# Gated linear attention and two feed-forward layers on one core: units ordered chunk by chunk, first groups of two units, weight splits moved beside the first group

## The chip, the cores and the metric

The kernel runs on one core of one Trainium2 chip. The metric is the device time of one execution in microseconds (us), start to end on that core; a lower number is better. Of the kernel before there are three timed runs and one profiled execution. The engines are TensorE (PE, matrix products; its weight loads are PEld), VectorE (DVE), ScalarE (ACT), GpSimd (POOL) and SyncE (SP), which here only issues DMAs.

## The reference, cut to what matters

```python
def _attn_ref(q, k, v, f_logit):                 # batch 4, heads 8, seq 768, head_dim 48
    f = 1.0 / (1.0 + np.exp(-f_logit))
    state = np.zeros((B, H, D, D))
    for t in range(S):
        state = f[:, :, t, :, None] * state + np.einsum('bhd,bhe->bhde', k[:, :, t], v[:, :, t])
        y[:, :, t] = np.einsum('bhd,bhde->bhe', q[:, :, t], state)
    return y
...
x = np.ascontiguousarray(attn_out.transpose(0, 2, 1, 3)).reshape(B * S, H * D)    # 3072 x 384
h = x @ w_in                                      # 384 -> 2048
g = np.maximum(h, 0.0) + np.log1p(np.exp(-np.abs(h)))
x = g @ w_out                                     # 2048 -> 384
...
h = x @ w_in                                      # second layer, other weights
g = np.where(h >= 1, h, np.where(h <= -1, 0.0, (h + 1) ** 2 / 4.0))
return g @ w_out
```

## The kernel before, in words

**Attention.** A *unit* is 128 consecutive tokens of one batch, all eight heads; there are 24, six per batch (`CHUNKS`). The recurrence is computed in chunks: the products of the forget gates run along the unit in a scan, keys are multiplied by the running product and queries by its inverse, the score matrix inside the unit is masked, and what came before the unit enters through a `state` of 48x48 per head. A unit has four preparation stages (`prep`, s = 0 to 3: an exponential on ScalarE; plus one and four scans on VectorE, then the keys on POOL; logarithm and exponential on ScalarE; a Newton step on VectorE, then the queries on POOL) and four main stages (`main`: 0 transposes the keys and forms the scores on TensorE; 1 copies the keys, masks the scores and forms the unit's result from the old state and the scores, then the *increment* of the state from keys and values; 2 updates the state on VectorE and splits the result's high part on ScalarE; 3 splits its low part on VectorE). In the kernel before, units follow one another within a batch, so each needs the state of the unit just before it.

**Feed-forward.** Every operand is split in a high and a low part of a reduced-precision type, and each product is three matmuls (`three`). The tokens go through in *groups* of 2 to 4 units (`SIZES`, so 256 to 512 columns); each group takes 16 *slots*, one for each of the 16 slices (128 wide) of the hidden layer. In slot s TensorE does `up` of slice s (9 matmuls) and `down` of slice s-2 (9 matmuls); between the two the slice goes through ScalarE, VectorE (`gated`), ScalarE (`split_hi`) and VectorE (`split_lo`). The order on every engine is written out by hand: `body(g)` is one group, and `MAIN` and `PREP` set at which slots of the group before a unit's stages stand. All engines run in program order and wait on semaphores.

**Start.** The weights of a layer are 16 slices; each is loaded in `w_raw` (6 buffers, so slice m waits for the split of slice m-6), copied to `w_hi` on ScalarE, and its rest formed as `w_lo` on VectorE (two of them on POOL). `first_group` and `rest_of_first` write out the opening: attention of the first three units, and all 16 splits, before `body` begins.

## Time and profile before

| what | value |
|---|---|
| median of 3 runs (lowest, highest) | 954.64 us (952.54, 954.88) |
| the profiled execution, its time | 954.34 us |
| the profiled execution, its span (first to last instruction) | 952.6 us |
| busy: PE, DVE, ACT, POOL | 909.5, 538.1, 446.2, 84.6 us |
| TensorE clock granted, mean | 0.985 of 2.4 GHz |
| moved by DMA | 49.8 MB |

The profile is of one execution. A line number such as L464 is a line of the kernel before. Busy time of the pipelined matmuls overlaps with their successors', so the distance from one start to the next tells more than the duration of one. The time of the profiled execution is 1.7 us above its span.

### The profile page before, as it was taken

Reading aid. Unit: us, or ns where it says so; the run is one execution under the profiler, and the core shown is the slowest. Engines: PE = TensorE matmul, PEld = TensorE weight load, DVE = VectorE, ACT = ScalarE, POOL = GpSimd, SP = SyncE. Lnnn points to the kernel's source line nnn. Section 1 sums busy time; section 2 is a strip of 40 time slices with the busy share of each in tenths; the row PEclk is TensorE's granted clock in tenths of the full one; section 3 lists DMA queues with packets and bytes.
Section 4 is the critical chain, followed back from the end, with each engine's and each line's share of the span. In section 5 each row is a group of like instructions: output and inputs, shape, how many; then the busy total and the mean of one; then the engine's idle time right before and its main releaser. Section 6 shows DMA issues by size and latency. Waiting matters only on the chain.

```text
span 952.6 us, 14831 instructions
## 1 busy us (share of the span) xinstructions
PE 909.5 (95%) x5742; PEld 765.7 (80%) x5742; DVE 538.1 (56%) x925; ACT 446.2 (47%) x837; POOL 84.6 (9%) x66
## 2 busy tenths in 40 slices
PE   5569999899999999999999999999999999999996
PEld 3469999889778787877888888888888888888885
DVE  4965576665655656566435555455555554554543
ACT  3465666556554655565467743233323333332322
POOL 3321021211210111012000010000000000000000
PEclk8789999999999999999999999999999999999998
DMA  9631133223212132131012210020010200200001
GB/s 214 190 94 40 39 81 63 57 55 64 65 40 55 57 71 47 40 119 54 1 67 86 81 67 0 1 67 1 20 47 0 67 1 1 67 1 1 33 1 36
DMA packets 18811, 49.77 MB, mean 52 GB/s; under 512 B 1968, under 2 KB 3120, under 8 KB 18736
## 3 DMA queue, kind: packets, MB, share of 16 engines
q1 hardware_dynamic: 18736, 48.77, 19.5%
q8 instruction: 48, 0.79, 0.3%
q14 instruction: 27, 0.22, 0.1%
HBM read 39.32 MB, written 9.44 MB: 51 GB/s over the span
## 4 chain that ended last, share of the span: by engine, by line
PE 87%; DVE 6%; issue 3%; ACT 2%; DMA 2%; POOL 0%; SPq 0%; DVEq 0%; ACTq 0%; POOLq 0%
PE h_ps L464 13%; PE y_ps L464 13%; PE h_ps L466 13%; PE y_ps L466 13%; PE h_ps L465 13%; PE y_ps L465 13%; PE a_ps L521 2%; PE c_ps L534 2%; PE a_ps L554 2%; DVE dec L805 1%; DVE g_lo L786 1%; PE c_ps L541 1%; PE c_ps L547 1%; PE c_ps L511 1%; DMA w_raw<-w 1%
## 5 line engine op out<-in xcount | busy, mean ns | idle before, releaser
L786 DVE TENSOR_TENSOR g_lo<-gate,g_hi 128x512 fp32r<-128x512 f32 (+2 forms) x208 | 142.4, 685 | 337.8 <-ACT g_hi L648 337.8
L464 PE MATMUL h_ps<-x_hi,w_hi 128*128 128x512 f32 (+2 forms) x624 | 238.0, 381 | 8.9 <-DVE gate L770 7.2
L464 PE MATMUL y_ps<-g_hi,w_hi 128*128 128x512 f32 (+2 forms) x624 | 234.3, 376 | 9.0 <-DVE y_sb L792 4.7
L465 PE MATMUL h_ps<-x_lo,w_hi 128*128 128x512 f32 (+2 forms) x624 | 233.3, 374 | 0.0
L466 PE MATMUL h_ps<-x_hi,w_lo 128*128 128x512 f32 (+2 forms) x624 | 233.2, 374 | 0.0
L466 PE MATMUL y_ps<-g_hi,w_lo 128*128 128x512 f32 (+2 forms) x624 | 232.7, 373 | 0.0
L465 PE MATMUL y_ps<-g_lo,w_hi 128*128 128x512 f32 (+2 forms) x624 | 232.7, 373 | 0.0
L636 ACT ACTIVATE soft<-h_ps 128x512 f32<-128x512 f32 x96 | 57.4, 598 | 260.0 <-PE h_ps L466 260.0
L464 PEld LDWEIGHTS y_ps<-g_hi,w_hi 128*128 128x128 f32 x624 | 117.6, 188 | 32.5 <-DVE g_lo L786 13.7
L464 PEld LDWEIGHTS h_ps<-x_hi,w_hi 128*128 128x128 f32 x624 | 117.7, 189 | 31.6 <-DVE w_lo L867 7.7
L632 ACT ACTIVATE soft<-h_ps 128x512 f32<-128x512 f32 (+2 forms) x112 | 60.1, 536 | 166.5 <-PE h_ps L466 166.4
L466 PEld LDWEIGHTS h_ps<-x_hi,w_lo 128*128 128x128 f32 x624 | 117.7, 189 | 19.1
L465 PEld LDWEIGHTS y_ps<-g_lo,w_hi 128*128 128x128 f32 x624 | 117.6, 188 | 18.7
L466 PEld LDWEIGHTS y_ps<-g_hi,w_lo 128*128 128x128 f32 x624 | 117.5, 188 | 18.8
L465 PEld LDWEIGHTS h_ps<-x_lo,w_hi 128*128 128x128 f32 x624 | 117.8, 189 | 17.9
L648 ACT ACTIVATE g_hi<-gate 128x512 fp32r<-128x512 f32 (+2 forms) x208 | 122.2, 587 | 6.0 <-DVE gate L770 3.9
L770 DVE SCALAR_TENSOR_TENSOR gate<-h_ps,soft 128x512 f32<-128x512 f32 (+2 forms) x112 | 68.5, 612 | 0.7
L778 DVE SCALAR_TENSOR_TENSOR gate<-soft,h_ps 128x512 f32<-128x512 f32 x96 | 66.0, 687 | 3.3
L775 DVE SCALAR_TENSOR_TENSOR soft<-soft 128x512 f32<-128x512 f32 x96 | 65.7, 685 | 0.0
L634 ACT ACTIVATE soft<-soft 128x512 f32<-128x512 f32 (+2 forms) x112 | 64.0, 571 | 3.6
L641 ACT ACTIVATE soft<-soft 128x512 f32<-128x512 f32 (+2 forms) x112 | 62.2, 555 | 0.0
L440 POOL TENSOR_TENSOR qkf_sb<-qkf_sb,inv 112x512 f32<-112x512 f32 x24 | 36.2, 1509 | 239.7 <-DVE inv L820 239.7
(76 smaller groups left out, 660.9 us busy)
## 6 DMA issues: line engine op xcount, KB each, us to landing
qkf_sb<-qkf SPq DMA_DIRECT2D x48, 288.0 KB, 5.0
w_raw<-w SPq DMA_DIRECT2D x32, 384.0 KB, 5.3
v_sb<-v SPq DMA_DIRECT2D x24, 320.0 KB, 5.3
qkf_sb<-x_mid SPq DMA_DIRECT2D x6, 768.0 KB, 6.2
out<-y_sb SPq DMA_DIRECT2D x6, 768.0 KB, 3.9
x_mid<-y_sb SPq DMA_DIRECT2D x4, 768.0 KB, 4.0
x_mid<-y_sb SPq DMA_DIRECT2D x2, 576.0 KB, 3.4
x_mid<-y_sb SPq DMA_DIRECT2D x1, 384.0 KB, 2.8
```

What stands on the lines that cost most here:

```text
L464: nc.tensor.matmul(out_ap, hi1, hi2, start=start, stop=False, skip_group_check=True)
L465: nc.tensor.matmul(out_ap, hi1, lo2, start=False, stop=False, skip_group_check=True)
L466: return nc.tensor.matmul(out_ap, lo1, hi2, start=False, stop=stop, skip_group_check=True)
L632: nc.scalar.activation(s, h, ACT.Abs).then_inc(abs_done, 1)
L634: nc.scalar.activation(s, s, ACT.Exp, scale=-1.0).then_inc(exp_done, 1)
L636: nc.scalar.activation(s, h, ACT.Relu, bias=1.0).then_inc(abs_done, 1)
L641: nc.scalar.activation(s, s, ACT.Ln, bias=1.0).then_inc(soft_done, 1)
L648: nc.scalar.activation(g_hi[:, t % 2, 0:g.n], gate[:, t % 2, 0:g.n], ACT.Copy).then_inc(ghi_done, 1)
L770: nc.vector.scalar_tensor_tensor(out=gt, in0=h, scalar=0.0, in1=s, op0=ALU.max, op1=ALU.add).then_inc(g_done, 1)
L775: nc.vector.scalar_tensor_tensor(out=s, in0=s, scalar=2.0, in1=s, op0=ALU.min, op1=ALU.mult).then_inc(sq_done, 1)
L778: nc.vector.scalar_tensor_tensor(out=gt, in0=s, scalar=0.25, in1=h, op0=ALU.mult, op1=ALU.max).then_inc(g_done, 1)
L786: nc.vector.tensor_tensor(g_lo[:, t % 2, 0:g.n], gate[:, t % 2, 0:g.n], g_hi[:, t % 2, 0:g.n].bitcast(F32), ALU.subtract).then_inc(glo_don ...
```

## The change

Units are numbered chunk by chunk through the batches: unit u is of batch u % 4, so units 0 to 3 are the first chunks of the four batches, units 4 to 7 the second chunks, and each batch has a state of its own; a unit needs the state that was made four units earlier, units 0 to 3 need none and units 20 to 23 make none. The layer-0 groups are 2, 2, 4, 4, 4, 4, 4 units (before 3, 2, 3, 4, 4, 4, 4). Before the first `body` stand two units and the splits of slices 0 to 3; slices 4 to 15 are split inside the first group's slots, slice s+4 in slot s (three of them in slot 2), and of these the high parts of 5, 7, 9, 11, 13 and 15 are copied by VectorE. The loads of a unit are three (forget gates, queries with keys, values) with their own semaphores and padded by the host to 112 rows, so no memsets of the padding stand ahead. The increment of the state is eight matmuls of 64 (or 48) rows by 64 columns in place of four of 112 by 96; the state is updated by two VectorE instructions over 112x256 in place of four over 48x192. The output tiles of a group are copied and stored one by one (three DMAs in place of one), each with its own semaphore.

```diff
-SIZES = ((3, 2, 3, 4, 4, 4, 4), (4, 4, 4, 4, 4, 4), (4, 4, 4, 4, 4, 4), (4, 4, 4, 4, 4, 4))
+SIZES = ((2, 2, 4, 4, 4, 4, 4), (4, 4, 4, 4, 4, 4), (4, 4, 4, 4, 4, 4), (4, 4, 4, 4, 4, 4))
-MAIN = {2: (4, 9), 3: (3, 7, 11), 4: (2, 5, 9, 12)}
+MAIN = {2: (7, 12), 3: (3, 7, 11), 4: (0, 4, 8, 12)}
+EARLY_STAGES = (0, 1, 3, 4)
+EARLY_STAGES_PE = (0, 2, 3, 4)
...
+def batch(u):
+    return u % B
+def has_past(u):
+    return u >= B
+def has_future(u):
+    return u < UNITS - B
...
+        def first_splits(slot):
+            return range(slot + 4, min(slot + 5, FT)) if slot > 2 else range(EARLY, slot + 5)
+
+        def hi_on_dve(m):
+            return EARLY <= m < FT and m % 2 == 1
...
-            return m in (1, 4, 2 * FT - 2, 2 * FT - 1)
+            return m in (0, 1, 2, 2 * FT - 2, 2 * FT - 1)
...
+                load_f(0)
+                load_f(1)
+                load_qk(0)
+                load_qk(1)
+                load_v(0)
+                load_v(1)
+                for m in range(4):
+                    load_w(m)
+                load_unit(2)
+                for m in range(4, RAW):
+                    load_w(m)
+                for m in range(RAW, RAW + 3):
                     load_w(m)
                 unit_left(0)
                 load_unit(3)
+                load_w(RAW + 3)
+                unit_left(1)
+                load_unit(4)
+                for m in range(RAW + 4, FT):
                     load_w(m)
...
+                for k in range(KT):
+                    sp.wait_ge(y_ps_free[k], g.G + 2)
+                    sp.dma_start(to[:, k, g.token:g.token + g.n], y_sb[:, k, 0:g.n]).then_inc(y_sb_free, 16)
...
+            def increment(u):
+                a_ps, kt = banks(u)[0], k_tok_of(u)
+                for p in range(PAIRS):
+                    for a, cols in ((0, slice(0, 64)), (1, slice(64, ROWS))):
+                        h = 2 * p + a
+                        mm = nc.tensor.matmul(a_ps[cols, p * HEAD:(p + 1) * HEAD], kt[:, p, cols],
+                                              v_sb[:, u % RING, h * HEAD:(h + 1) * HEAD],
+                                              start=True, stop=True, skip_group_check=True)
+                mm.then_inc(kv_done, 1)
...
             def split_w(m):
                 if pool_splits(m):
                     return
-                dve.wait_ge(whi_done, m + 1)
+                if hi_on_dve(m):
+                    dve.wait_ge(w_in[m % RAW], 16 * (m // RAW + 1))
+                    nc.vector.tensor_copy(w_hi[:, m % FT, :], w_raw[:, m % RAW, :]).then_inc(whi_done_dve, 1)
+                    dve.wait_ge(whi_done_dve, hi_count(m, True))
+                else:
+                    dve.wait_ge(whi_done, hi_count(m, False))
```

The order of VectorE at the start of the first group, before the change (behind the attention of three units come splits of slices of weights in a row, two of gated and g_lo among them, until the steady alternation of gate and g_lo begins):

```order
L860 TENSOR_TENSOR x_lo<-c_ps,x_hi 128x3x128
L800 TENSOR_SCALAR inv<-inv 112x512
L805 SCALAR_TENSOR_TENSOR dec<-inv,cap 112x128 x4
L867 TENSOR_TENSOR w_lo<-w_raw,w_hi 128x768 x2
L770 SCALAR_TENSOR_TENSOR gate<-h_ps,soft 128x384
L786 TENSOR_TENSOR g_lo<-gate,g_hi 128x384
L815 TENSOR_TENSOR worst<-worst,dec 112x4
L817 SCALAR_TENSOR_TENSOR dec<-dec,inv 112x512
L820 SCALAR_TENSOR_TENSOR inv<-dec,inv 112x512
L867 TENSOR_TENSOR w_lo<-w_raw,w_hi 128x768 x5
L770 SCALAR_TENSOR_TENSOR gate<-h_ps,soft 128x384
L786 TENSOR_TENSOR g_lo<-gate,g_hi 128x384
```

And after the change, on VectorE, slots 2 and 3 of the first group (256 columns now):

```order
L811 SCALAR_TENSOR_TENSOR gate<-h_ps,soft 128x256
L929 TENSOR_TENSOR w_lo<-w_raw,w_hi 128x768
L925 CAST w_hi<-w_raw 128x768
L929 TENSOR_TENSOR w_lo<-w_raw,w_hi 128x768 x2
L827 TENSOR_TENSOR g_lo<-gate,g_hi 128x256
L811 SCALAR_TENSOR_TENSOR gate<-h_ps,soft 128x256
L925 CAST w_hi<-w_raw 128x768
L929 TENSOR_TENSOR w_lo<-w_raw,w_hi 128x768
L842 TENSOR_SCALAR inv<-inv 112x512
L861 SCALAR_TENSOR_TENSOR dec<-inv,cap 112x128 x3
L827 TENSOR_TENSOR g_lo<-gate,g_hi 128x256
L861 SCALAR_TENSOR_TENSOR dec<-inv,cap 112x128
```

The splits have moved from ahead of the slots into them, between a gate and its g_lo, and one of a unit's four scans has moved behind g_lo.

On TensorE a later unit's second main stage before the change, in which L534 brings in the state and L554 is the increment:

```order
L534 MATMUL c_ps<-qkf_sb,state 32x128 x12
L541 MATMUL c_ps<-scores,v_sb 32x128 x8
L547 MATMUL c_ps<-scores,v_sb 32x128 x8
L554 MATMUL a_ps<-v_sb,k_tok 112x96 x4
L464 MATMUL h_ps<-x_hi,w_hi 128x384
```

The same stage of unit 2 after the change:

```order
L547 MATMUL c_ps<-scores,v_sb 32x128 x8
L554 MATMUL c_ps<-scores,v_sb 32x128 x8
L564 MATMUL a_ps<-v_sb,k_tok 64x64
L564 MATMUL a_ps<-v_sb,k_tok 48x64
L564 MATMUL a_ps<-v_sb,k_tok 64x64
L564 MATMUL a_ps<-v_sb,k_tok 48x64
L564 MATMUL a_ps<-v_sb,k_tok 64x64
L564 MATMUL a_ps<-v_sb,k_tok 48x64
L564 MATMUL a_ps<-v_sb,k_tok 64x64
L564 MATMUL a_ps<-v_sb,k_tok 48x64
```

The twelve matmuls with the state are gone for this unit (units 4 and later keep them), and the increment has become eight narrower ones.

## Rows read from the trace of the kernel before

**Rows 1.** The granted clock and span of the core.

```profile
core 0: 952.6 us, clock 0.985
```

**Rows 2.** Stretches: us, busy time (and instructions) of each engine, clock, DMA share, GB/s.

```profile
0.00:59.36 59.36, 32.58 (x301) 23.12 (x301) 45.01 (x73) 27.39 (x45) 22.62 (x24) 0.84 0.77 199
59.36:116.91 57.55, 57.11 (x440) 55.39 (x441) 30.06 (x59) 33.17 (x73) 3.86 (x3) 0.96 0.16 33
116.91:169.46 52.55, 50.10 (x541) 47.24 (x539) 36.37 (x84) 34.48 (x86) 10.09 (x8) 1.00 0.30 65
...
240.89:491.41 250.52, 247.44 (x1850) 201.74 (x1851) 143.52 (x261) 140.44 (x253) 32.15 (x22) 1.00 0.21 52
491.41:556.82 65.41, 65.41 (x290) 53.77 (x289) 36.67 (x55) 47.61 (x80) 1.99 (x1) 1.00 0.27 85
556.82:945.31 388.49, 388.07 (x1710) 320.52 (x1708) 201.82 (x307) 120.76 (x218) 1.84 (x1) 1.00 0.07 23
```

**Rows 3.** Timeline (start, duration, idle before), ScalarE.

```profile
9.32 0.63 ACT L670 ACTIVATE inv<-qkf_sb 112x512 f32<-112x512 f32 x1 [7.23 <-DMA v_sb<-v]
```

**Rows 4.** Timeline, ScalarE and then TensorE, start of the stream.

```profile
56.56 0.84 ACT L661 ACTIVATE w_hi<-w_raw 128x768 fp32r<-128x768 f32 x1 [1.99 <-DMA w_raw<-w]
...
59.36 0.66 PE L464 MATMUL h_ps<-x_hi,w_hi 128*128 128x384 f32 x1 [5.39 <-DVE gate L770]
```

**Rows 5.** Stretches of the opening, columns as in Rows 2.

```profile
2.00:20.00 18.00, 11.14 (x30) 5.41 (x30) 7.07 (x16) 4.55 (x9) 6.70 (x12) 0.81 0.98 202
18.00:24.00 6.00, 4.71 (x86) 4.04 (x84) 4.25 (x7) 3.68 (x6) 2.65 (x2) 0.89 0.99 383
36.00:56.00 20.00, 12.53 (x125) 10.35 (x124) 18.69 (x33) 12.64 (x22) 4.51 (x2) 0.99 0.89 250
40.00:50.00 10.00, 6.31 (x60) 4.99 (x60) 9.82 (x18) 4.97 (x10) 1.92 (x1) 1.00 0.95 275
50.00:60.00 10.00, 4.00 (x20) 3.74 (x21) 7.92 (x12) 7.03 (x13) 4.52 (x1) 0.84 0.53 125
```

**Rows 6.** VectorE, groups by shape: count | busy us, mean ns | idle before.

```profile
L805 DVE TENSOR_TENSOR_SCAN dec<-inv,cap 112x128 f32<-112x128 f32 x96 | 41.7, 495 | 0.8
L867 DVE TENSOR_TENSOR w_lo<-w_raw,w_hi 128x768 fp32r<-128x768 f32 x28 | 29.3, 1068 | 0.6 <-ACT w_hi L661 0.6
...
L831 DVE TENSOR_TENSOR scores<-a_ps,causal 128x512 f32<-128x512 f32 x23 | 15.9, 691 | 16.8 <-PE b_ps L521 16.8
...
L800 DVE TENSOR_SCALAR inv<-inv 112x512 f32<-112x512 f32 x24 | 12.6, 526 | 7.7 <-ACT inv L670 7.5
...
L770 DVE SCALAR_TENSOR_TENSOR gate<-h_ps,soft 128x256 f32<-128x256 f32 x16 | 6.7, 420 | 0.1
```

**Rows 7.** ScalarE, groups by shape.

```profile
L634 ACT ACTIVATE soft<-soft 128x256 f32<-128x256 f32 x16 | 6.7, 418 | 0.5
```

**Rows 8.** Chain that ended last (start, us, what), a unit of attention.

```profile
121.28 0.12 PE y_ps L466
121.40 0.39 PE c_ps L511 x4
...
122.88 0.32 PE h_ps L464
...
125.22 0.79 PE c_ps L534 x24
...
126.88 0.32 PE h_ps L464
...
139.38 0.95 PE a_ps L554 x8
```

**Rows 9.** Timeline of the end, ScalarE and SyncE.

```profile
945.31 1.09 ACT L654 ACTIVATE y_sb<-y_ps 128x512 f32<-128x512 f32 x2 [3.17 <-PE y_ps L466]
...
946.42 0.38 SPq L375 DMA_DIRECT2D out<-y_sb  x1
```

**Rows 10.** POOL, one group.

```profile
L437 POOL TENSOR_TENSOR qkf_sb<-qkf_sb,dec 112x512 f32<-112x512 f32 x24 | 36.7, 1528 | 142.1 <-DVE dec L805 142.1
```

More of the change, by code:

```diff
@@ L91, with main_at @@
 MAIN_SLOT = make_slots()
-def main_at(g, slot):
+def main_at(g, slot, first=EARLY_STAGES):
     at = FT * g.index + slot
-    return [(u, at - m) for u, m in MAIN_SLOT.items() if 0 <= at - m < STAGES] if g.layer == 0 else []
+    if g.layer:
+        return []
+    stages = {u: first if u < 2 * FIRST else STAGES for u in MAIN_SLOT}
+    return [(u, stages[u].index(at - m)) for u, m in MAIN_SLOT.items() if at - m in stages[u]]
 def prep_at(g, slot):
@@ L539, in main @@
                         for j in range(4):
-                            h = 4 * tile + j
-                            nc.tensor.matmul(c_ps[HALF * j:HALF * (j + 1), t], v_sb[:, slot, h * D:h * D + HALF],
-                                             scores[:, h % 2, h // 2, :], start=False, stop=True, skip_group_check=True)
+                            pair, rows = 2 * tile + j // 2, slice(64 * (j % 2), 64 * (j % 2) + D)
+                            nc.tensor.matmul(c_ps[HALF * j:HALF * (j + 1), t], st[rows, pair, 0:HALF],
+                                             q[rows, pair, :], start=(tile == 0), stop=False, skip_group_check=True)
@@ new lines, in result @@
+                pe.wait_ge(v_in[u % RING], 16 * (u // RING + 1))
+                pe.wait_ge(masked, 2 * u + 2)
+                for tile in range(2):
+                    t = slice(tile * P, (tile + 1) * P)
+                    for j in range(4):
+                        h = 4 * tile + j
+                        nc.tensor.matmul(c_ps[HALF * j:HALF * (j + 1), t], v_sb[:, u % RING, h * HEAD:h * HEAD + HALF],
+                                         sc[:, h % 2, h // 2, :], start=(tile == 0 and not has_past(u)),
+                                         stop=True, skip_group_check=True)
@@ L564, in body, with main @@
+            def main(u, s):
+                if s == 0:
+                    turn_keys(u)
+                    score(u)
+                if s == 1:
+                    result(u)
+                    if has_future(u):
+                        increment(u)
             def body(g):
@@ L704, in body @@
                     of, t = (g, slot) if slot < FT else (nxt, slot - FT)
+                    for m in first_splits(slot) if g.G == 0 else ():
+                        split_w(m)
                     for u, s in main_at(g, slot):
@@ L752, in _ @@
             log(LAYER0[0], 1)
-            rest_of_first(prep, split_w)
             for g in FIRST_RUN:
@@ L893, in body @@
                     gated(of, t)
+                    for m in first_splits(slot) if g.G == 0 else ():
+                        split_w(m)
                     for u, s in main_at(g, slot):
@@ L971, in again @@
                 split_lo(g, 0)
[L973 to L976 removed]
+            dve.wait_ge(consts, 6)
+            prep(0, 1)
+            prep_end(0, 1)
+            keys(0)
+            prep(1, 1)
+            prep_end(1, 1)
+            keys(1)
+            prep(0, 3)
+            prep_end(0, 3)
+            queries(0)
+            prep(1, 3)
+            prep_end(1, 3)
+            queries(1)
+            main(0, 1)
+            main(1, 1)
+            main(0, 3)
+            main(1, 3)
+            split_w(3)
             gated(LAYER0[0], 0)
+            main(0, 2)
             split_lo(LAYER0[0], 0)
[L979 removed]
+            main(1, 2)
             for g in FIRST_RUN:
```

461 lines of the change are left out of this document (222 added, 239 removed).

## The prediction

> **What bounds the kernel now.** I read the clock and span first [rows 1], then cut the span at the group boundaries [rows 2], then looked at the opening [rows 3 to 5], and last at single durations [rows 6 to 10].
>
> The reader is to see two regimes. From 59.36 us on TensorE is the bound: in every stretch it is busy 95% or more, and a group of 512 columns without attention takes 65.41 us for 288 matmuls, 0.227 us each, with no gap [rows 2]. Ahead of 59.36 it is not: in that stretch TensorE is busy 32.6 us, VectorE 45.0 and DMA 0.77 of the time [rows 2]. The first exponential starts at 9.32 us after a wait for a load of a whole unit [rows 3]; the last slice's high part waits for its DMA until 56.56, and TensorE, after 5.39 us of waiting for the gate behind that split, starts its stream at 59.36 [rows 4]. So the change has about 59 us of opening to attack, plus what it takes off a unit on TensorE, where every us counts, since nothing hides it.
>
> **Step 1: until the first group's slots begin.** Now only the forget gates (0.23 MB a unit) must land before the first exponential, and no padding memsets precede the loads. In the kernel before a whole unit (0.9 MB) was there at 9.32 [rows 3]. I take 5 us (bounds: 4, and 8 if the small load gains little). From there the chain, in the times of [rows 3, 6, 7, 8]: two activations of 0.6 (6.2 us); four scans at 0.495 (8.2); keys 0.69 (8.9; this is the mask's row, which has the same 512 elements); the second unit's scans and keys 2.7 (11.6); the first unit's two Newton passes and queries, three times 0.69 (13.7); the same for the second (15.8); scores 1.1, which is 1.48 less the transposes' 0.39 (16.9); masks 1.4 (18.3); result 0.9 (19.2); high and low parts, 0.5 each (20.2); two `up` of 9 matmuls at 0.12 (22.4; 2.2 more if the clock is at the lower level); three activations of 0.4 and a gate 0.42 (24.0); two increments and two state updates, of which about 1.5 us show (25.5). The slots begin at about **25 us** (22 to 30), where the kernel before had its stream at 59.36 after three slots' `up`.
>
> **Step 2: the first group, 16 slots.** TensorE needs 288 x 0.12 = 34.6 us, plus units 2 and 3 without a past (1.48 + 0.88 + increment 0.5 = 2.9 each) and the main stages of unit 4 (3.7): 44 us. VectorE has more. By the rows: 16 gates at 0.42 and 16 g_lo of the same size, 13.5; 12 low parts at 1.07, 12.8; four units' plus-one and scans at 0.53 + 4 x 0.495, 10.0; three times two Newton passes at 0.69, 4.2; three pairs of masks at 1.37, 4.1; two state updates at 0.42 and two x_lo between 0.42 and 0.68, 2.0 [rows 6]. The six copies of 128x768 are not in the trace: nearest are the one-source instruction over 512 elements at 0.53 and the subtraction over the same 768 at 1.07; they have one source, so I take 0.6, 3.6 in all (bounds 3.2 and 6.4). Sum 50.2 us, 3.1 a slot, where TensorE's 18 matmuls take 2.2. They stand between a gate and its g_lo, and TensorE's `down` waits for that g_lo, so in slots 2 to 11 VectorE is the bound and nothing hides it. TensorE ends the group one `down` and the second half of unit 4 later, 3.3 us: 25 + 50.2 + 3.3 = **78.5 us**. If VectorE did not bind, 25 + 44 = 69. ScalarE (16 x 4 activations at about 0.4, six high parts and the units' shares, about 41 us) lies under it.
>
> Loads until slice 15: 16 slices of 128x768 words (0.39 MB) and five units of 112x1536 and 128x512 (0.95 MB), 11.0 MB. At 250 GB/s, the rate of the busy stretch 36 to 56 [rows 5], the last lands at 3 + 44 = 47 us; VectorE comes to slice 15 in slot 11 at about 58. At the opening's 202 GB/s it would be 57, at 383 it would be 32 [rows 5]. So the loads are just hidden at the middle rate; slices 9 and 10 may cost 1 or 2 us, and this cover goes below 200 GB/s.
>
> The Trainium skill ("SBUF — State Buffer", Who interferes with whom) says that a VectorE copy from SBUF to SBUF takes a port pair that it shares with GpSimd, and that the later of the two is blocked for the whole instruction. What this kernel's rows show of POOL beside VectorE is only what the means of [rows 6] hold of it. If each of the six copies waited for one whole POOL multiplication of 1.53 us [rows 10], the group would end 9.2 us later. By the rows I add nothing more: the means were taken with POOL at the same work, and it has only seven such instructions in this group.
>
> **Step 3: the groups behind.** A group with four units' main stages took 250.52 / 3 = 83.5 us [rows 2]; two of those twelve units had no increment (0.95 us, [rows 8]), so 84.1 with all. A unit thus costs (84.1 - 65.4) / 4 = 4.67, of which matmuls are 1.48 + 1.66 + 0.95 = 4.1 [rows 8]. The new increment is 16 instructions (each matmul of these counts twice, as L534's twelve are x24) of 64 columns: at the pace of L541 and L547, 32 instructions in 1.66 - 0.79 = 0.87, they take 0.44; at the pace of L554, 0.12 each, 1.9. They are narrow like the former, so I take 0.5, a gain of 0.45 a unit (bounds +0.5 and -0.95). Then: group 1 (256 columns, units 5 to 8): 34.6 + 4 x 3.65 = 49.2, plus waits; the same kind of group before had 52.55 - 34.6 - 11.35 = 6.6 of waits with three units, one of them without increment (4.1 + 4.1 + 3.15) [rows 2]; I take 8, so 57. Groups 2 and 3: 84.1 - 1.8 = 82.3 each. Group 4, one unit without increment: 81.8. Group 5, units 21 to 23 only and none with increment: 65.4 + 3 x 3.72 = 76.6. Group 6: 65.4. The second layer: 388.5, untouched [rows 2]. Sum 834.1.
>
> Output tiles one by one: a group with 512 columns and nothing else already shows no wait at its ends [rows 2], so this gains only at the last group. There two copies take 1.09 from 945.31, the store is issued at 946.42 and the span ends 7.3 us after TensorE [rows 9]; now tile 0 is copied two thirds of a `down` (1.4) earlier, and the last store is a third of the size. I take 1.7 off: 5.6.
>
> **Sum.** 78.5 + 834.1 + 5.6 = 918.2 us of span; with the 1.7 between span and time 919.9, against 954.34 of the same execution; the median of the runs is 0.3 above that. I predict **920 us**, 3.6% below.
>
> **The rivals.**
> *A, the forecast*: VectorE binds in the first group. 913 to 929, chance 0.5.
> *B, the first group goes at TensorE's pace*, because starts on VectorE overlap and the means hold contention that need not recur. Group 0 ends at 69 to 71: about 911. For it: TensorE kept its pace through the 256-column group, where VectorE was busy 36.4 of 52.6 us [rows 2]. Against: ten slots in a row have more VectorE than TensorE work. 0.2.
> *C, the loads bind*: the padded rows (2 and 4 KB in place of 6) go no faster than the opening's 202 GB/s, and unit 3 and 4, issued ahead of slices 9 and 10, hold these up. Slice 15 at 57 to 62 us, behind it 20 us of TensorE work: 933. 0.12.
> *D, the narrow increments gain nothing or cost*: 15 units from group 1 on at 0.45 to 1.4 more: 927 to 941. 0.1.
> *E, the other sign: TensorE falls to its lower clock level in the first group.* In the stretch 50 to 60, with TensorE busy 4.0 of 10 us, the granted clock was 0.84, a part of it at 1.2 GHz; with 6.3 of 10 busy it was 1.00 [rows 5]. In slots 2 to 11 TensorE is busy 2.2 of 3.1 us, which is nearer to the latter. If it stayed at 1.2 GHz, its 44 us would be 88 and pass VectorE's 50; the group ends at 113 and the time is 954, no gain left. If it stayed there through group 1 too, whose 49 us of matmuls would be 98 in place of 57, the time is 995. It turns the sign when the lower level outlasts the first group by some 4 us. The Trainium skill ("TensorE: Matmul & The Clock Gate", What's actually happening) states that a clock gate halves the rate when the engine has been idle; the rows agree that it fell only in stretches with long waits. 0.05, of which 0.03 beyond the first group.
> The rest, 0.03, is something that I do not see, on either side.
>
> **How the numbers follow.** The time is that of A. The range 908 to 938 takes in A, most of B and C and the near half of D, and leaves out about 0.15. About 3 us (0.3%) is what this measurement tells from no change. Slower by more than that needs E beyond the first group: 0.03. The same: 0.02. Faster: 0.95.
>
> **What the changed kernel's profile would show.** Step 1: the first `body` matmul at 22 to 30 us; the first scan before 8. Step 2: the first group's copy of y_sb at about 78, VectorE busy over 90% until slice 15 is split, and TensorE's waits there on g_lo; a wait of VectorE for w_raw would speak for C; a granted clock of half over the group for E. Step 3: L564 at 0.5 us a unit, groups 2 and 3 at 82 us, the second layer unchanged at 388. I am wrong if the first group ends outside 70 to 90, or if the increments take over 1 us.

## The result: 922.1 us, and the profile after

| | before | changed |
|---|---|---|
| median | 953.72 us (952.54 to 954.88, 4 runs) | 922.12 us (919.89 to 923.53, 4 runs) |
| ratio | | 0.9667, 95% interval 0.9642 to 0.9691 |
| span of the profiled execution | 952.6 us | 920.5 us |

The forecast was 920, between 908 and 938. The granted clock and span, which answer to [rows 1]:

```profile
core 0: 920.5 us, clock 0.996
```

The span of the changed kernel, cut at the end of the opening and at each group's copy of y_sb, with the columns of [rows 2]:

```profile
0.00:25.90 25.90, 18.88 (x170) 11.78 (x171) 14.43 (x30) 14.26 (x25) 6.64 (x13) 0.93 0.81 250
25.90:79.94 54.04, 47.23 (x460) 43.84 (x460) 45.94 (x89) 34.75 (x86) 8.98 (x7) 0.97 0.39 122
79.94:135.06 55.12, 54.72 (x692) 50.39 (x692) 39.36 (x87) 35.34 (x87) 10.36 (x8) 1.00 0.26 78
135.06:216.80 81.74, 81.74 (x632) 66.10 (x624) 46.69 (x87) 47.60 (x87) 10.28 (x8) 1.00 0.18 53
216.80:299.46 82.66, 82.66 (x664) 66.99 (x656) 46.94 (x86) 48.02 (x87) 10.28 (x8) 1.00 0.19 57
299.46:382.13 82.67, 82.67 (x664) 67.00 (x656) 46.96 (x86) 48.03 (x87) 10.28 (x8) 1.00 0.19 57
382.13:460.66 78.53, 78.53 (x567) 63.78 (x560) 36.12 (x64) 45.29 (x82) 6.45 (x5) 1.00 0.15 53
460.66:526.07 65.41, 65.41 (x290) 53.75 (x289) 36.67 (x56) 48.52 (x82) 2.00 (x1) 1.00 0.28 85
526.07:914.56 388.49, 388.07 (x1710) 320.42 (x1708) 201.40 (x306) 120.45 (x218) 2.01 (x1) 1.00 0.07 23
```

Two things are to be seen. From 135 us to 526, where the second layer's stretch begins, TensorE has no gap at all, where [rows 2] had 3.1 us of them in 250.5. And the only stretch left with idle TensorE, behind the opening, is the first group: 47.2 us busy in 54.0. The last two stretches took to the hundredth what they took before.

The start of the chain, ScalarE's first exponential and TensorE's first `up` in a slot (answers to [rows 3, 4]):

```profile
4.03 0.63 ACT L696 ACTIVATE inv<-qkf_sb 112x512 f32<-112x512 f32 x1 [1.94 <-DMA qkf_sb<-qkf]
...
25.90 0.39 PE L465 MATMUL h_ps<-x_hi,w_hi 128*128 128x256 f32 x1 [1.04 <-DVE state L907]
```

What TensorE waited for between 24 and 82 us (total, times, longest):

```profile
PE y_ps L465 <- DVE g_lo L827: 4.1, 5, 1.2
PE h_ps L465 <- issue: 2.1, 1, 2.1
PE h_ps L465 <- DVE state L907: 1.0, 1, 1.0
PE a_ps L521 <- POOL qkf_sb L440: 0.7, 2, 0.3
```

The waits for g_lo are the announced ones. The 2.1 us with no releaser ("issue") were not, and led to the fastest kernels of this study. Here is the place, VectorE first and then TensorE:

```profile
66.58 0.42 DVE L811 SCALAR_TENSOR_TENSOR gate<-h_ps,soft 128x256 f32<-128x256 f32 x1
67.36 0.42 DVE L907 TENSOR_TENSOR state<-a_ps,inv 112x256 f32<-112x256 f32 x1 [0.35 <-PE a_ps L564]
67.70 0.15 DVE L855 TENSOR_TENSOR worst<-worst,dec 112x4 f32<-112x4 f32 x1
67.89 0.69 DVE L857 SCALAR_TENSOR_TENSOR dec<-dec,inv 112x512 f32<-112x512 f32 x1
69.79 0.43 DVE L827 TENSOR_TENSOR g_lo<-gate,g_hi 128x256 fp32r<-128x256 f32 x1 [1.21 <-ACT g_hi L671]
70.13 0.68 DVE L870 SCALAR_TENSOR_TENSOR inv<-dec,inv 112x512 f32<-112x512 f32 x1
70.73 0.42 DVE L811 SCALAR_TENSOR_TENSOR gate<-h_ps,soft 128x256 f32<-128x256 f32 x1
71.06 0.55 DVE L917 TENSOR_TENSOR x_lo<-c_ps,x_hi 128x384 fp32r<-128x384 f32 x1
...
69.37 0.28 PE L467 MATMUL y_ps<-g_hi,w_lo 128*128 128x256 f32 x1
71.72 0.35 PE L465 MATMUL h_ps<-x_hi,w_hi 128*128 128x256 f32 x1 [2.06 <-issue]
```

TensorE's instruction at 71.72 is the first `up` of group 1. This `up` needs x_lo of unit 3, which VectorE finishes at 71.61. Its high part had been there since 67.25, but on VectorE x_lo stands a slot later, behind a Newton pass that is not urgent. Just behind that idle, TensorE's clock fell; stretches of the same trace, the third last number is the granted clock:

```profile
70.00:72.00 2.00, 0.28 (x2) 0.32 (x3) 2.00 (x5) 0.58 (x2) 1.11 (x1) 1.00 0.81 254
72.00:73.00 1.00, 1.00 (x11) 1.00 (x10) 0.97 (x3) 0.00 (x0) 0.16 (x1) 1.00 0.00 0
73.00:76.00 3.00, 3.00 (x20) 2.72 (x20) 1.61 (x5) 1.92 (x5) 0.87 (x1) 0.53 0.03 5
76.00:77.00 1.00, 1.00 (x14) 0.92 (x12) 0.00 (x0) 0.04 (x1) 0.40 (x1) 0.70 0.00 0
```

From group 1's first `up` to its second (slots 16 and 17 in the count from group 0's start) it took 5.32 us (71.72 to 77.04). In the kernel with whole units below, where the clock did not fall here, the same piece took 3.79 (73.49 to 77.28). So this fall to the 1.2 GHz level cost 1.5 us. Falls of the clock are probably most of the spread of each median here: the four runs of the changed kernel had mean clocks of 0.996, 0.997, 0.996 and 0.999, and took 922.4, 921.8, 923.5 and 919.9.

### The profile page after: what moved, and what is told of

Same layout as the page of the kernel before. It is cut to its first block, busy times and chain, and to the rows that moved or that the text cites. A ratio compares the mean times of both kernels' runs of the same rounds, so it can differ in the third digit from the quotient of the medians.

```text
span 920.5 us, 14986 instructions
## 1 busy us (share of the span) xinstructions
PE 899.9 (98%) x5810; PEld 744.0 (81%) x5810; DVE 515.2 (56%) x881; ACT 442.3 (48%) x833; POOL 67.3 (7%) x59
## 4 chain that ended last, share of the span: by engine, by line
PE 93%; DVE 3%; issue 1%; ACT 1%; DMA 1%; POOL 0%; SPq 0%; DVEq 0%
PE h_ps L465 15%; PE h_ps L467 14%; PE h_ps L466 14%; PE y_ps L465 14%; PE y_ps L467 14%; PE y_ps L466 14%; PE a_ps L521 2%; PE c_ps L535 1%; PE a_ps L564 1%; PE c_ps L547 1%; PE c_ps L554 1%; PE c_ps L509 1%; PE c_ps L539 1%; PE h_ps L500 1%; DMA qkf_sb<-qkf 1%
## 5 line engine op out<-in xcount | busy, mean ns | idle before, releaser
L827 DVE TENSOR_TENSOR g_lo<-gate,g_hi 128x512 fp32r<-128x512 f32 (+1 forms) x208 | 135.2, 650 | 354.9 <-ACT g_hi L671 354.0
L465 PE MATMUL h_ps<-x_hi,w_hi 128*128 128x512 f32 (+1 forms) x624 | 238.0, 381 | 4.4 <-issue 2.1
L465 PE MATMUL y_ps<-g_hi,w_hi 128*128 128x512 f32 (+1 forms) x624 | 233.7, 374 | 4.5 <-DVE g_lo L827 4.5
L467 PE MATMUL y_ps<-g_hi,w_lo 128*128 128x512 f32 (+1 forms) x624 | 232.9, 373 | 0.0
L466 PE MATMUL y_ps<-g_lo,w_hi 128*128 128x512 f32 (+1 forms) x624 | 232.8, 373 | 0.0
L466 PE MATMUL h_ps<-x_lo,w_hi 128*128 128x512 f32 (+1 forms) x624 | 232.8, 373 | 0.0
L467 PE MATMUL h_ps<-x_hi,w_lo 128*128 128x512 f32 (+1 forms) x624 | 232.7, 373 | 0.0
L671 ACT ACTIVATE g_hi<-gate 128x512 fp32r<-128x512 f32 (+1 forms) x208 | 122.2, 587 | 4.8 <-DVE gate L811 2.7
L811 DVE SCALAR_TENSOR_TENSOR gate<-h_ps,soft 128x512 f32<-128x512 f32 (+1 forms) x112 | 67.9, 607 | 1.9 <-ACT soft L664 1.9
L657 ACT ACTIVATE soft<-soft 128x512 f32<-128x512 f32 (+1 forms) x112 | 63.9, 571 | 3.6
L664 ACT ACTIVATE soft<-soft 128x512 f32<-128x512 f32 (+1 forms) x112 | 62.1, 554 | 0.0
```

The costliest lines, as they stand in the source:

```text
L465: nc.tensor.matmul(out_ap, hi1, hi2, start=start, stop=False, skip_group_check=True)
L466: nc.tensor.matmul(out_ap, hi1, lo2, start=False, stop=False, skip_group_check=True)
L467: return nc.tensor.matmul(out_ap, lo1, hi2, start=False, stop=stop, skip_group_check=True)
L657: nc.scalar.activation(s, s, ACT.Exp, scale=-1.0).then_inc(exp_done, 1)
L664: nc.scalar.activation(s, s, ACT.Ln, bias=1.0).then_inc(soft_done, 1)
L671: nc.scalar.activation(g_hi[:, t % 2, 0:g.n], gate[:, t % 2, 0:g.n], ACT.Copy).then_inc(ghi_done, 1)
```

## The experiments

Each is the changed kernel with the one edit shown, and ran against the kernel before on the same chip. "Copy of group 0" is where VectorE's copy of y_sb starts, 79.94 in the changed kernel. The groups behind it took the same time in all of these but one, so the end of group 0 carries the verdict where the median can't.

### Splits ahead of the slots instead of beside them

```
-                    for m in first_splits(slot) if g.G == 0 else ():
-                        split_w(m)
...
+            for m in range(EARLY, FT):
+                split_w(m)
             for g in FIRST_RUN:
                 body(g)
```

> The changed kernel (922.1 us) with the splits of slices 4 to 15 put back ahead of the first slot on ScalarE and VectorE; nothing is left out. My theory: in the changed kernel VectorE bounds the first group because these splits (12 low parts, 6 copies, about 16 us) stand in its slots. Put ahead, the slots wait for the last load, about 48 us in place of 25.9, but the first group then shrinks from 54 us to about 49, since VectorE no longer binds: the copy of the first group at about 97, time about 940. Rival (the splits are hidden in the slots, the group's 54 us have another cause, such as latency between the engines): the group keeps its 54 us, copy at about 102, time about 945. Rival of the other kind (the gain came from elsewhere, the place of the splits matters little): under 926.

932.31 us (931.78 to 934.53), ratio 0.9779 (0.9764 to 0.9794): 10.2 more than the change. Copy of group 0 at 92.17. TensorE's first `up` in a slot, the stretch ahead of it, and behind it the first 5 us of the group and the whole group:

```profile
45.64 0.55 PE L465 MATMUL h_ps<-x_hi,w_hi 128*128 128x256 f32 x1 [16.57 <-DVE gate L811]
...
24.81:45.64 20.83, 3.22 (x47) 2.91 (x42) 15.96 (x23) 6.81 (x13) 0.00 (x0) 0.71 0.68 223
45.64:50.80 5.16, 5.16 (x25) 5.16 (x26) 3.38 (x9) 2.54 (x7) 0.79 (x1) 0.53 0.02 5
45.64:92.17 46.53, 44.34 (x442) 42.11 (x442) 30.12 (x71) 29.62 (x78) 9.02 (x7) 0.95 0.14 43
```

Ahead of the slots the splits put the start off by 19.7 us (25.90 to 45.64); beside them they lengthen the group by 7.5 (46.5 to 54.0). The difference is the 12.2 us by which group 0's copy moved. (The median moved by 10.2 only, because the profiled execution, 934.53 us, was the slowest of the four.) It is the largest part of the change's 32 us that any experiment here moved. Slots without splits run at TensorE's pace (44.3 busy of 46.5), where I had expected 49. The lower clock is in both groups: behind the idle of 16.57 us it stood at its 1.2 GHz level for the first 5 us here, at a cost of about 2.5 us (an estimate, half of 5.16), and the changed kernel's group held 1.5 us of it.

This leaves much of the 32 us without an experiment. The slots of the kernel before began at 59.36 and these at 45.64, with the splits ahead in both. The 13.7 us between are in two units ahead of the slots in place of three, the loads, and the opening's stages, of which only the loads were tried below. Nor were the group sizes and the slots of the stages (`MAIN`) tried apart.

### The six high parts on ScalarE

```
         def hi_on_dve(m):
-            return EARLY <= m < FT and m % 2 == 1
+            return False
```

> The changed kernel with all high parts of the slices copied on ScalarE, none on VectorE; nothing is left out. If VectorE alone bounds slots 2 to 11, the first group ends earlier by what the six copies take there, in the trace four of 0.55 and two of about 1.6 us: 3 to 5 us, time 917 to 919. Rival (ScalarE, which has 0.2 to 0.7 us of idle time a slot there, becomes the bound with 6 more copies of 0.84): no gain or a loss, 921 to 925.

919.93 us (918.92 to 921.33), ratio 0.965 (0.9637 to 0.9664); copy of group 0 at 76.58, 3.36 earlier. Of that, 1.5 is a clock that did not fall at 72 to 76 in this execution and 0.8 an opening that was earlier (first gate at 23.26 in place of 24.06). So about 1.0 us is the edit's own. Whether the clock stayed up by chance or through the edit is open. ScalarE has the room (VectorE waited 0.9 us for its copies). The six copies on VectorE gain nothing in this kernel; they cost about 1 us. That is little for 5.3 us of work taken off an engine busy 97% in those slots: TensorE had waited for g_lo 4.1 us in all, and waits 3.0 now, so there was little to gain there.

### Five low parts on POOL

```
         def pool_splits(m):
-            return m in (0, 1, 2, 2 * FT - 2, 2 * FT - 1)
+            return m in (0, 1, 2, 6, 8, 10, 12, 14, 2 * FT - 2, 2 * FT - 1)
```

> The low parts of slices 6, 8, 10, 12 and 14 go to POOL, five subtractions of 128x768 less on VectorE (0.96 us each, 4.8 in all) in the group where VectorE was taken to be the bound. If VectorE's own work is the bound and POOL runs beside it freely: group 0 ends up to 4 us earlier, 918. My theory: it is not free. In the changed kernel's trace VectorE's instructions of 128x768 took 0.55 (CAST) and 0.96 (L929) alone, but 1.53, 1.62 and 2.02 where a POOL multiplication ran beside them. POOL would then be busy for some 9 us more beside VectorE, and each overlap holds one of the two up for an instruction: 921 to 926, and rows of VectorE with 0.5 to 1.5 us on top in the slots of these slices.

923.76 us (921.2 to 924.57), ratio 0.9678 (0.9659 to 0.9697); copy at 81.28, and that without a fall of the clock, so 2.8 us later than the change's 79.94 less 1.5. The theory of contention holds. VectorE in this kernel, then POOL:

```profile
35.17 2.71 DVE L827 TENSOR_TENSOR g_lo<-gate,g_hi 128x256 fp32r<-128x256 f32 x1 [0.48 <-ACT g_hi L671]
...
40.25 1.49 DVE L855 TENSOR_TENSOR worst<-worst,dec 112x4 f32<-112x4 f32 x1
...
46.09 2.05 DVE L827 TENSOR_TENSOR g_lo<-gate,g_hi 128x256 fp32r<-128x256 f32 x1
...
35.77 1.82 POOL L445 TENSOR_TENSOR w_lo<-w_raw,w_hi 128x768 fp32r<-128x768 f32 x1
39.78 1.94 POOL L445 TENSOR_TENSOR w_lo<-w_raw,w_hi 128x768 fp32r<-128x768 f32 x1 [2.19 <-ACT w_hi L686]
...
45.83 2.04 POOL L445 TENSOR_TENSOR w_lo<-w_raw,w_hi 128x768 fp32r<-128x768 f32 x1 [1.06 <-ACT w_hi L686]
```

A g_lo of 0.42 us takes 2.05 when POOL's subtraction has begun just before it, and a look at 112x4 elements takes 1.49 for 0.15. Both end when POOL's instruction ends. The g_lo of 2.71 us stands behind two of POOL in a row, a multiplication from 34.51 and the subtraction from 35.77. g_lo is what TensorE waits for (6.7 us in this trace, 4.1 in the change's).

### A unit loaded whole

```
-                load_f(0)
-                load_f(1)
-                load_qk(0)
-                load_qk(1)
-                load_v(0)
-                load_v(1)
+                load_unit(0)
+                load_unit(1)
...
                     act.wait_ge(f_in[j], 16 * (u // RING + 1))
+                    act.wait_ge(qk_in[j], 16 * (u // RING + 1))
+                    act.wait_ge(v_in[j], 16 * (u // RING + 1))
```

> The changed kernel with the first units loaded whole, one after the other, and the first exponential waiting for the whole unit (all three loads), as before. My theory: the opening is a chain from the first landing, so that the first exponential starts at 8 to 9 us in place of 4.03 and the slots begin 3 to 5 us later; time 925 to 927. Rival (the opening waits for loads of queries, keys and weights further down, so the early forget gates buy little): 922 to 923.5.

923.17 us (922.44 to 924.2), ratio 0.9687 (0.9674 to 0.97): 1.05 more, as the rival said. ScalarE's first exponential in this kernel, VectorE's first gate in it:

```profile
6.44 0.63 ACT L694 ACTIVATE inv<-qkf_sb 112x512 f32<-112x512 f32 x1 [4.35 <-DMA v_sb<-v]
...
25.86 0.42 DVE L809 SCALAR_TENSOR_TENSOR gate<-h_ps,soft 128x256 f32<-128x256 f32 x1 [1.94 <-ACT soft L660]
```

Forget gates by themselves bring the exponential 2.4 us forward (4.03 for 6.44) and the first gate 1.8 (24.06 for 25.86). The kernel before had its exponential at 9.32 [rows 3]. So a little under half of that step's gain comes from the forget gates alone. The rest is in what this edit leaves as it is, such as the smaller rows and the absent memsets; which of these was not tried.

### The increment in 112x96, as before

```
-                    for a, cols in ((0, slice(0, 64)), (1, slice(64, ROWS))):
-                        h = 2 * p + a
-                        mm = nc.tensor.matmul(a_ps[cols, p * HEAD:(p + 1) * HEAD], kt[:, p, cols],
...
+                    mm = nc.tensor.matmul(a_ps[0:ROWS, p * 2 * D:(p + 1) * 2 * D], kt[:, p, 0:ROWS],
+                                          v_sb[:, u % RING, 2 * p * HEAD:2 * p * HEAD + 2 * D],
```

The state gets other values by this; the instructions around it are the same.

> The changed kernel with the increment of the state as four matmuls of 112 rows by 96 columns, as before, in place of eight of 64 or 48 by 64. The state's values are then not those of the recurrence (that part of the computation is changed), all instructions behind it are the same. My theory: 0.95 us in place of about 0.5 for each of the 18 increments of units 2 to 19, most of them with TensorE as the bound: groups 2 and 3 longer by 1.8 us each, time longer by 7 us (6 to 8), 929. Rival (increments lie in waits of TensorE anyway, or the two forms cost the same): 922 to 924.

925.15 us (923.89 to 926.06), ratio 0.9702 (0.9687 to 0.9717): 3.0 more where 7 was expected. The groups with four units took 0.69 to 0.73 more each, 0.18 a unit. TensorE with this kernel's increment and the `up` behind it, and then the same of the changed kernel (start, duration):

```profile
157.84 1.02 PE L562 MATMUL a_ps<-v_sb,k_tok 128*112 128x96 f32 x8
158.65 0.48 PE L465 MATMUL h_ps<-x_hi,w_hi 128*128 128x512 f32 x1
```

```profile
156.11 0.68 PE L564 MATMUL a_ps<-v_sb,k_tok 128*64 128x64 f32 x16
156.72 0.50 PE L465 MATMUL h_ps<-x_hi,w_hi 128*128 128x512 f32 x1
```

From start to start 0.81 against 0.61. The chain's 0.95 [rows 8] held the wait for the next instruction's data too, and was not this price.

### One wait, one copy and one store a group

```
-                    if t == 0:
-                        pe.wait_ge(y_ps_free[k], g.G + 1)
+                    if t == 0 and k == 0:
+                        for i in range(KT):
+                            pe.wait_ge(y_ps_free[i], g.G + 1)
...
-                    sp.dma_start(to[:, k, g.token:g.token + g.n], y_sb[:, k, 0:g.n]).then_inc(y_sb_free, 16)
+                sp.dma_start(to[:, :, g.token:g.token + g.n], y_sb[:, :, 0:g.n]).then_inc(y_sb_free, 16)
```

> The three output tiles of a group are again waited for, copied and stored as one: TensorE starts the next group's first down only when all three tiles are copied out, and there is one store. The prediction said that this matters at the last group alone: 1.7 us, 923.8 us. The traces say otherwise: in the kernel before, TensorE waited for VectorE's copy of y_sb (L792) at four group ends with units beside them, 2.4, 1.2, 0.6 and 0.6 us, 4.7 in all, and in the changed kernel at none. My theory now: those waits come back where VectorE is late, in the groups of 256 and of 512 columns, 2 to 5 us, and 1.7 at the end: 926 to 929, with waits of y_ps on DVE y_sb in the trace. Rival: the ends stay hidden, since there is less work on VectorE at a group's end in the new order: 922 to 924.

922.7 us (921.22 to 924.02), ratio 0.9674 (0.9656 to 0.9692). My new theory falls: no wait for y_sb came back, and all groups behind the first took what they took in the changed kernel. The end cost what the prediction said and a little more. From the copy of group 6 to the end of the span it is 920.9 - 524.28 = 396.6 us, and in the changed kernel 920.5 - 526.07 = 394.4: 2.2 us. The two profiled executions differ by 0.4 us of span all the same, since the opening of this one was 1.8 us earlier (first gate at 22.3 us for 24.06), with a clock that did not fall there. The medians differ by 0.6, which is less than the spread of either, so the 2.2 us are the traces' word and not theirs.

The waits of the kernel before, which I had overlooked, are gone for another reason. This is that kernel: the sum of TensorE's waits (2.4 us at the group's end at 170, 1.2 at that at 241, 0.6 at each of the next two) and VectorE ahead of the copy at 240.89:

```profile
PE y_ps L464 <- DVE y_sb L792: 4.7, 4, 2.4
...
236.97 0.69 DVE L820 SCALAR_TENSOR_TENSOR inv<-dec,inv 112x512 f32<-112x512 f32 x1
237.58 0.42 DVE L800 TENSOR_SCALAR inv<-inv 112x512 f32<-112x512 f32 x1
238.03 2.35 DVE L805 TENSOR_TENSOR_SCAN dec<-inv,cap 112x128 f32<-112x128 f32 x4
240.31 0.66 DVE L786 TENSOR_TENSOR g_lo<-gate,g_hi 128x512 fp32r<-128x512 f32 x1
```

VectorE had a unit's scans just ahead of the group's last g_lo. In the changed kernel it stood idle for 2.79 us at that place (ahead of the g_lo at 216.19). I put this down to the order of the units' stages; it was not tried apart.

### A result that waits for the last unit's state

```
-                    pe.wait_ge(state_done, u - B + 1)
+                    pe.wait_ge(state_done, min(u, UNITS - B))
```

> A unit's result waits for the state update of the unit just before it in the list, as in the old order through a batch, and no longer for that of four units ago (which is what it needs when the four batches take turns). Nothing else changes. Theory: units stand four slots apart and a state is updated in the slot behind its increment, so the chunk by chunk order gives TensorE no freedom that it uses: 922, trace the same within 0.1 us at every group's end. Rival: in the first group, where VectorE is behind, the update of the last unit comes late and TensorE waits for it, 1 to 3 us: 923 to 925.

921.12 us (918.87 to 922.12), ratio 0.9654 (0.9636 to 0.9672): nothing, as the theory said. All groups behind the first took the same within 0.01 us. This tried the wait alone. The other thing that the turn of the batches changes, that the four units without a past and their shorter results come first, was not tried.

### Splits two slots ahead instead of four

```
-            return range(slot + 4, min(slot + 5, FT)) if slot > 2 else range(EARLY, slot + 5)
+            return range(slot + 2, min(slot + 3, FT))
```

> In the first group slot s splits slice s+2 in place of s+4, so that VectorE's 16 low parts and copies are spread until slot 13 in place of 11. VectorE's total is the same, but TensorE needs slice s only in slot s, and the last slots, where TensorE now is the bound (no wait of VectorE until 63.6 us, waits behind it), take some of it. Theory: TensorE's work is moved ahead, under the first slots, and the group ends 1 to 3 us earlier: 919 to 921. Rival: two slots of lead are too few, TensorE waits for a split that stands behind a unit's scans on VectorE: 922 to 926.

924.07 us (921.54 to 925.09), ratio 0.9687 (0.9668 to 0.9706). The rival's number holds. In a pair of traces with the same opening (first gate at 22.92 and 22.93) and one fall of the clock each, this copy of group 0 is at 80.82, the last experiment's at 78.80. The waits for g_lo went from 4.1 to 5.9 us, the longest 2.3. TensorE's waits are for g_lo and not for a split, so the rival's wait is there in another form. My reading is that the last slots, which had TensorE as their bound, got VectorE's load as well; that was not tried further.

### x_lo of units 2 and 3 a slot earlier

```
-                if s == 3:
+                if s == (2 if FIRST <= u < 2 * FIRST else 3):
                     split_x(u, c_ps)
```

> Units 2 and 3 get their low part x_lo (L917) on VectorE in the slot in which ScalarE writes the high part, ahead of the Newton pass, in place of a slot later. In the changed kernel's trace x_hi of unit 3 is there at 67.25, but VectorE comes to x_lo only at 71.06, behind two Newton instructions, a g_lo and a gate, and TensorE stands idle from 69.66 to 71.72 before the next group's first up, 2.06 us in every trace so far. Theory: that idle goes, and group 0's copy comes 2 us earlier. In five of the seven traces without the splits ahead the clock then fell to its lower level for some 3 us soon behind this idle, which costs 1.6; if the idle brings it about, that goes too: 918.5 to 920 in all. Rival: VectorE waits in order for x_hi and its g_lo comes later, so that TensorE waits for that in place of x_lo, no gain: 922.

917.79 us (916.28 to 919.58), ratio 0.9618 (0.96 to 0.9636): 4.3 us below the change. The wait is gone from the list, and group 0 from its first gate to its copy took 51.79 us (25.27 to 77.06) where the changed kernel took 55.88. Of these 4.1, 2.06 are the idle, 1.5 the clock and 0.5 other waits. On "five of seven" in the expectation: all nine traces above have this idle, and in four of them (the change, wide increment, one store, last unit's state) the clock fell within 2 us behind it. In that of the later splits it fell ahead of it, behind a wait of 2.3 us. In the four traces with x_lo earlier it fell nowhere from 62 to 80 us. That fits with the idle as a cause, without proving it: after the same idle it stayed up in the other four. There is a rival that these traces can't exclude. The four that fell have the changed kernel's splits in group 0 as they are, and so has one of those that stayed up (whole units); the other three have them on other engines or in another place.

### Both together, and a longer warm-up

```
-                if s == 3:
+                if s == (2 if FIRST <= u < 2 * FIRST else 3):
...
         def hi_on_dve(m):
-            return EARLY <= m < FT and m % 2 == 1
+            return False
```

> The same, and all six high parts on ScalarE, which alone gave 919.93. Theory: the two add, since one takes VectorE's load off slots 2 to 11 and the other an order at the group's last slots: 917 to 918, group 0's copy at 74 to 75. Rival: with less on VectorE the x_lo came early enough anyway (no: the 2.06 us idle was there in that trace too), so 920.

919.45 us (917.68 to 920.45), ratio 0.9637 (0.9621 to 0.9653). The trace says what was expected, copy at 75.43, from the first gate 50.72 us, 1.07 less than with VectorE's copies. The median says 1.7 more, though the two kernels' five times overlap (917.68 to 920.45, and 916.28 to 919.58). The next kernel has one more warm-up matmul as well:

```
             pe.wait_ge(consts, 6)
-            keep_warm(3)
+            keep_warm(4)
```

> The same as the last, and one more warm-up matmul on TensorE ahead of the first unit's transposes. In the changed kernel's trace the warm-ups end at 6.27, TensorE stands idle until 8.27, and behind it the granted clock is at its lower level until 11.6, and the first gate starts at 24.06; in three other traces, where the warm-ups themselves took 5.0 to 5.5 in place of 4.3 us and the idle was 1.0 to 1.5, the clock stayed up and the gate started at 22.3 to 23.3. Theory: the longer warm-up closes the idle, and every execution has the early gate: 0.5 to 1 us off the median, 916.5 to 917.5, and less spread. Rival: the clock falls later instead, or the warm-up delays the transposes by 0.5: no gain or 0.5 lost, 917.5 to 918.5.

918.08 us (915.53 to 918.97), ratio 0.9626 (0.9612 to 0.9641). Its profiled execution is the fastest of all (span 913.6, clock 1.00), its four others are 2.4 to 3.4 us slower.

### x_lo earlier and the longer warm-up alone

> x_lo a slot earlier and the longer warm-up, with the six high parts on VectorE as in the changed kernel. The kernel with x_lo earlier alone has the lowest median so far, 917.79, though its trace has the half clock from 9.5 to 13 us and its first gate at 25.27; the one with all three edits has 918.08 with its first gate at 22.48. Theory: once TensorE no longer waits for x_lo, it is indifferent which engine makes the high parts, and the warm-up is worth up to 1 us: 916.5 to 917.5. Rival: the high parts on ScalarE are worth 1 us, as the lengths from the first gate to the copy say (51.8 us with them on VectorE, 50.7 on ScalarE), and the medians of five runs hide it under the clock's fall in single executions: then 918 to 919 here, and its trace has a first group of 51.8 from its first gate.

916.66 us (916.21 to 917.63), ratio 0.9617 (0.9603 to 0.963), with a spread of 1.4 us, the smallest in this study. The opening of the changed kernel, and then that of this one:

```profile
6.00:8.00 2.00, 0.27 (x1) 0.00 (x0) 1.28 (x4) 1.63 (x3) 0.00 (x0) 1.00 1.03 238
8.00:12.00 4.00, 3.73 (x8) 2.01 (x9) 3.79 (x10) 1.65 (x4) 0.00 (x0) 0.57 1.03 348
```

```profile
6.00:9.00 3.00, 2.75 (x4) 0.67 (x2) 1.28 (x4) 1.75 (x3) 0.00 (x0) 1.00 0.99 246
9.00:14.00 5.00, 4.75 (x18) 2.48 (x18) 4.76 (x12) 2.68 (x5) 0.00 (x0) 1.00 1.05 354
```

With 2.0 us of idle TensorE ahead of the transposes the clock was low behind them; with 0.5 it was not. The changed kernel and its twelve variants agree: in the seven traces with 1.9 to 2.8 us of idle there the clock fell, in the six with 0.5 to 1.5 it did not, and from the first transpose to the first gate it took 15.5 to 15.8 us in the seven and 14.2 in the six. So a fall here costs about 1.4 us. Yet four of the six have the short warm-up, and the longer one of the experiment before this left 1.1 us of idle. Part of that idle is chance, and what the longer warm-up adds is not shown.

Nor do the medians show it. This kernel and the one with x_lo earlier alone ran on different chips, where the kernel before took 953.3 and 954.55 us. Against their own kernel before the two have the same ratio, 0.9617 and 0.9618, so the 1.1 us between their medians is no gain of the warm-up. Group 0 took 51.78 us from its first gate (23.49 to 75.27), exactly what the rival took from the traces. With x_lo earlier, the copies on ScalarE shorten group 0 by 1.1 us in both pairs of traces. The ratios say neither yes nor no: 0.9637 for 0.9618 in the first pair, and 0.9626 for 0.9617 in the second, with intervals that overlap in both. What stays open is why the copies' 1 us doesn't come out in five runs with x_lo early, where about 2 us did with x_lo late; falls of the clock behind the idle, which only the latter kernels have, can be a part of that.

## Why the prediction was right, step by step

The number was right within 0.3%, and the sum's parts show why that is partly luck.

**Step 1, the opening: right.** First `up` in a slot at 25.90, predicted 25; first exponential at 4.03, on the lower bound; first scan at 5.43. A low clock from 8 to 12 us took about 1.4 us of the gain back; the prediction had it as an "if" of 2.2 on the two `up`, and it came at the transposes.

**Step 2, the first group: the end was right (79.94 for 78.5), the account of it was not.** VectorE is nearly saturated in the slots with splits, busy 97% from 25.90 to 63.66 without one wait for a load, and TensorE waits for its g_lo. How tight that bound is was overrated: TensorE was busy 33.0 of these 37.8 us, and 5.3 us of VectorE's work taken away gained 1.0. VectorE's work was 45.9 us, not 50.2: alone, a low part takes 0.96, not 1.07, and a scan 0.41 in the mean, not 0.495, since the means of [rows 6] held contention. And VectorE stood idle for 8.1 us of the group's 54.0, most of it behind 63.66, where TensorE binds; the sum added all sixteen slots of VectorE's work end to end and put that idle at nothing. Two terms that the sum did not have made the end come out: 2.06 us for x_lo and 1.5 for the clock. Without these two the group would have ended at about 76 (24.06 and the 51.8 of the kernel with x_lo earlier), between the 78.5 and rival B's 69 to 71. Rival B was wrong, since TensorE's waits for g_lo are real. So errors of both signs cancelled, and that the end fits within 1.4 us is luck.

**Contention with POOL: told as a bound, and real.** VectorE of the changed kernel in two places, and POOL beside them:

```profile
27.00 0.55 DVE L925 CAST w_hi<-w_raw 128x768 fp32r<-128x768 f32 x1
...
41.53 1.53 DVE L925 CAST w_hi<-w_raw 128x768 fp32r<-128x768 f32 x1
...
49.09 1.62 DVE L925 CAST w_hi<-w_raw 128x768 fp32r<-128x768 f32 x1
...
41.36 1.28 POOL L440 TENSOR_TENSOR qkf_sb<-qkf_sb,inv 112x512 f32<-112x512 f32 x1 [6.30 <-DVE inv L870]
...
49.01 1.29 POOL L437 TENSOR_TENSOR qkf_sb<-qkf_sb,dec 112x512 f32<-112x512 f32 x1 [6.36 <-DVE dec L861]
```

Two of six copies, one subtraction (2.02 for 0.96) and two additions of one (1.39 and 0.91 for 0.42) were held up, 4.6 us together. "I add nothing more, seven such instructions" was right for the sum, because the means of [rows 6] held about 3 us of it (12 low parts at 0.11, 16 scans at 0.09, 4 additions of one at 0.11), and wrong as a description: it is no small share on each instruction but a whole POOL instruction on a few. The Trainium skill ("SBUF — State Buffer", Who interferes with whom) says that VectorE and GpSimd share a port pair, that copies and instructions with two SBUF inputs are among those that can meet there, and that the order of issue decides which of the two is blocked. Here POOL had begun first each time and VectorE ended 0.3 to 0.8 us behind it; the trace agrees. The scores' masks at 62.13 with one input from PSUM took their usual 0.68 beside POOL, which agrees too.

**Loads: hidden, rival C wrong.** They came at 318 GB/s between 30 and 40 us and were all but over by 41, not 47. Its price of 933 did not follow from its terms either: slice 15 at 57 to 62 and 20 us behind it end the group at 77 to 82, which is hardly later than the forecast's 78.5.

**Step 3: the sum was right to 0.5 us (834.6 for 834.1), several terms of it were not.** The increment gained 0.20 a unit, not 0.45. The state read in two pieces, which I had not priced, costs 0.12 (0.81 from start to start for L535 and L539, 0.69 for L534). And TensorE's waits in the three groups, 3.1 us or 0.26 a unit, are gone (2.3 of them for y_sb at the ends, the others for g_lo), where I had written that the ends show none: I had looked at a group that has no units beside it. 0.20 - 0.12 + 0.26 is 0.34; measured is 4.67 - 4.31 = 0.36. Group 1 had 0.4 us of waits, not 8, but 54.7 us of work, not 49.2. The 8 was a misreading: the row that it was taken from has TensorE busy 50.1 of 52.55 us, so at most 2.5 were waits. The work was priced too low. A unit with a past costs 4.3 us from start to start and not the 3.65 of its matmuls alone (2.6 for four), 18 of the `up` matmuls are the next group's and have 512 columns (1.9), and a part of one more unit's result, about 0.9, lies on this side of the copy, which group 2 was shorter by. Group 5 was 1.9 us longer than computed: the trace has four units' results in it, not three. Rival D is wrong in sign, right in that the increment gains little.

**The end:** 5.9 us for 5.6. **Rival E:** the lower level came in two stretches of 3 to 4 us, and cost about 1.5 us each, where the rival had it last for a group. Its argument from the busy share does not hold: 6.3 of 10 us busy went with 1.00, but 11.1 of 18, the same share, with 0.81 [rows 5]. Ahead of every fall in the changed kernel's trace stood an idle.

## What to carry to other kernels

When work is put beside a stream, list for every instruction of the stream's engine what it needs next and see where that stands in the other engine's order: the costliest surprise here was one short instruction (x_lo) that was ready to run 4 us before its turn, and it showed in the trace as a wait with no releaser. A price for a block of matmuls is its start to the start of the next block in the timeline, not its row in the chain. And where single executions differ by 3 us, compare the lengths of stretches in the traces, and then still look at the medians, each against its own kernel before: two medians from different chips here differed by 1.1 us with the same ratio.

## What the runs showed of the hardware

- TensorE's clock fell to its lower level within 2 us behind an idle of 2.06 us in four of nine traces, and in none of four in which that idle was gone; the low stretch lasted some 3 us and cost 1.5. In the opening it fell in all seven traces with 1.9 to 2.8 us of idle ahead of the transposes and in none of six with 0.5 to 1.5. The Trainium skill ("TensorE: Matmul & The Clock Gate", HAM oscillation) tells of idle gaps as the cause; these traces fit that, though behind the 2.06 us the fall came in only part of them.
- Eight matmuls of 64 and 48 columns by 64 take 0.61 us, four of 112x96 take 0.81: an increment with two thirds of the products costs three quarters.
- The changed kernel's loads ran at 300 GB/s from 2 to 20 us, where the kernel before had 202, and at 318 between 30 and 40. The kernel before reached 383 as well, from 18 to 24 [rows 5]. Shapes and order of the loads both changed; which of them does it was not tried.
